# Attention on one core: the two halves of each tile of weighted values are turned by a transpose, then added and divided on VectorE, in place of fp32 products with two stacked identities

## The diff under test

The constant `fold` is gone. `fold` makes one transpose of 128 x 128 for each tile, so that `misc` holds both halves beside each other (128 columns a tile). VectorE adds the two halves of the fold's tiles in one `tensor_reduce` over a strided view of PSUM, writes `x_sum` in SBUF, waits for that, and multiplies from `x_sum` by the inverse row sums.

```diff
--- before.py
+++ after.py
@@ -58,7 +58,6 @@
 for _name, _n in (
     ("ident", P),
     ("ones", P),
-    ("fold", DH),
     ("desc", QT * E),
     ("first", QT),
     ("tokens", QT),
@@ -85,7 +84,6 @@
     p = np.arange(P)[:, None]
     put("ident", np.eye(P))
     put("ones", 1.0)
-    put("fold", p % DH == np.arange(DH)[None])
     put("desc", np.tile(E - np.arange(E), QT)[None])
     put("first", (p == 0) & (np.arange(QT)[None] == 0))
     put("tokens", np.arange(QT)[None] * P + p)
@@ -125,7 +123,6 @@
     SHARED = QT - 1
     MAIN = (QT - 1) * P
     ident = consts[:, 0:P]
-    two_idents = consts[:, _CONST["fold"][0]:_CONST["fold"][1]]
 
 
     k_nat = [sb(f"k_nat{i}", [P, KT, DH]) for i in range(2)]
@@ -149,6 +146,7 @@
     row_inv = sb("row_inv", [P, NT])
     x_pair = sb("x_pair", [P, QT - 1, 2, DH])
     x_rest = sb("x_rest", [P, DH])
+    x_sum = sb("x_sum", [P, 3, DH])
     pad_row = sb("pad_row", [P, ROW])
 
     scores = ctx.enter_context(nc.psum_tensor("scores", [P, NC, 512], F32))
@@ -159,7 +157,7 @@
 
     names = ("kA_loaded kB_loaded qA_loaded qB_loaded vA_loaded vB_loaded cleared pool_step split_done "
              "v_split mid_step mid_split pool_go prep_done prep_evac q_turned q_high q_low scores_done neg_done exp_done turned "
-             "win_loaded win_hi pad_step high_done low_done mid_done av_done acc_evac fold_done fold_evac eps_done inv_done x_stored")
+             "win_loaded win_hi pad_step high_done low_done mid_done av_done acc_evac fold_done fold_summed sum_go fold_evac eps_done inv_done x_stored")
     s = {n: sem("a_" + n) for n in names.split()}
     k_loaded, q_loaded, v_loaded = ([s[c + h + "_loaded"] for h in "AB"] for c in "kqv")
 
@@ -466,8 +464,7 @@
             def fold(g):
 
                 for i, n in enumerate(FOLDS[g]):
-                    mm = nc.tensor.matmul(misc[:, i * DH:(i + 1) * DH], out_t[:, n * P:(n + 1) * P],
-                                          two_idents, start=True, stop=True)
+                    mm = nc.tensor.transpose(misc[:, i * P:(i + 1) * P], out_t[:, n * P:(n + 1) * P], ident)
                 mm.then_inc(s["fold_done"], 1)
 
             def do_extra(j, n, slot, before, after):
@@ -692,15 +689,21 @@
                 if g == 0:
                     dve.wait_ge(s["x_stored"], 48 * pair + 1)
                 dve.wait_ge(s["fold_done"], 4 * pair + g + 1)
+                nc.vector.tensor_reduce(
+                    x_sum[:, 0:len(tiles)],
+                    misc[:, 0:len(tiles) * P].rearrange("p (t h d) -> p t d h", t=len(tiles), h=2), AX.X, ALU.add
+                ).then_inc(s["fold_summed"], 1)
+                dve.wait_ge(s["fold_summed"], 4 * pair + g + 1)
+                dve.sem_inc(s["sum_go"], 1)
                 i = 0
                 if tiles[0] == SHARED:
-                    nc.vector.tensor_scalar(x_rest[:], misc[:, 0:DH], row_inv[:, SHARED:SHARED + 1], None, ALU.mult)
+                    nc.vector.tensor_scalar(x_rest[:], x_sum[:, 0], row_inv[:, SHARED:SHARED + 1], None, ALU.mult)
                     i = 1
                 two = tiles[i:]
                 par = int(two[0] > SHARED)
                 t = two[0] - par * (SHARED + 1)
                 nc.vector.tensor_tensor(
-                    x_pair[:, t:t + 2, par], misc[:, i * DH:(i + 2) * DH].rearrange("p (t d) -> p t d", t=2),
+                    x_pair[:, t:t + 2, par], x_sum[:, i:i + 2],
                     row_inv[:, two[0]:two[0] + 2].unsqueeze(2).to_broadcast([P, 2, DH]), ALU.mult
                 ).then_inc(s["fold_evac"], 1)
```

## What the kernel has to compute

```python
def _attn_ref(q, k, v):                      # q, k, v: [4, 8, 1152, 64]
    B, H, S, D = q.shape
    q_pool = q.reshape(B, H, S // 2, 2, D).mean(axis=3)
    scores = 1.0 / np.sqrt(D) * np.matmul(q_pool, k.transpose(0, 1, 3, 2))
    attn = np.exp(scores - np.max(scores, axis=-1, keepdims=True))
    attn = attn / (np.sum(attn, axis=-1, keepdims=True) + 1e-09)
    return np.matmul(attn, v).astype(np.float32)

def reference(**kwargs):
    attn_out = _attn_ref(**attn_kwargs)
    x = np.ascontiguousarray(attn_out.transpose(0, 2, 1, 3)).reshape(B, S, H * D)
    x = _moe_ref(x=x, **moe_kwargs)
    return _moe2_ref(x=x, **moe2_kwargs)
```

## Where the time went without the edit

| what | value |
|---|---|
| median of three runs | 1181.0 us |
| the profiled execution's own time / its span | 1183.34 us / 1181.7 us |
| TensorE matmul (PE) busy | 1098.2 us, 93% |
| TensorE weight load (PEld) busy | 1015.1 us, 86% |
| VectorE (DVE) busy | 701.6 us, 59% |
| ScalarE (ACT) busy | 595.3 us, 50% |
| GpSimd (POOL) busy | 578.5 us, 49% |
| mean granted TensorE clock | 0.97 |

### One profiled run, no edit

The page is one execution under the profiler, slowest core; times in us unless marked ns, Lnnn a source line. Parts: engine busy times, 40 slices in busy tenths (PEclk is TensorE's granted clock), DMA queues, the critical chain, the costliest instruction groups (busy, mean ns, idle before and its releaser), DMA issues.

```text
span 1181.7 us, 23679 instructions
## 1 busy us (share of the span) xinstructions
PE 1098.2 (93%) x7289; PEld 1015.1 (86%) x7290; DVE 701.6 (59%) x1319; ACT 595.3 (50%) x1168; POOL 578.5 (49%) x739
## 2 busy tenths in 40 slices
PE   5999999999999999999699999999757999799997
PEld 5999999999999999999689999989736787677785
DVE  4878887787878778788544262626613532543522
ACT  4777777777777777777252333324204312522311
POOL 5888888888888888886220010000224400440400
PEclk9999999999999999999798999999868999899999
DMA  6456543345554345543320103010165412430110
GB/s 207 132 150 159 154 130 112 110 141 149 159 148 130 112 109 147 149 119 100 112 71 1 40 31 121 9 67 19 59 211 188 157 36 89 181 121 31 36 45 22
DMA packets 68157, 125.92 MB, mean 107 GB/s; under 512 B 8286, under 2 KB 19678, under 8 KB 68128
## 3 DMA queue, kind: packets, MB, share of 16 engines
q10 hardware_dynamic: 23376, 52.59, 15.1%
q1 hardware_dynamic: 38768, 53.01, 14.8%
q0 software_dynamic: 5984, 19.95, 4.9%
HBM read 69.25 MB, written 57.33 MB: 107 GB/s over the span
## 4 chain that ended last, share of the span: by engine, by line
PE 40%; DVE 4%; DMA 3%; ACT 2%; issue 2%; POOL 0%; DVEq 0%; ACTq 0%; SPq 0%; POOLq 0%
PE second_ps L1679 10%; PE first_ps L1671 8%; PE wide L945 8%; PE tall L945 5%; PE tall L1014 3%; PE smalls L1014 3%; PE ht_ps L1663 1%; DMA w_raw<-moe_w 1%; DMA rows_in<-sorted_tokens 1%; PE xt_ps L1656 1%; DVE spatial_l L1327 1%; DVE val L1321 1%; ACT spatial_h L1181 1%; DVE w_l L1808 1%; PE smalls L1085 1%
## 5 line engine op out<-in xcount | busy, mean ns | idle before, releaser
L667 DVE TENSOR_SCALAR_CACHE_REDUCE probs<-scores 128x1152 f32<-128x1152 f32 x144 | 195.4, 1357 | 84.1 <-PE scores L493 84.0
L493 PE MATMUL scores<-k_t,q_t 128*128 128x384 f32 x960 | 196.4, 342 | 4.0 <-DVE q_t L672 1.9
L640 ACT CAST pt_h<-ring 128x384 fp32r<-128x384 f32 x288 | 138.7, 481 | 95.6 <-PE ring L500 93.5
L500 PE MATMUL ring<-consts,probs 128*128 128x128 f32 x1296 | 180.5, 273 | 0.9 <-DVE pt_l L729 0.9
L602 ACT ACTIVATE probs<-probs,neg_max 128x1152 f32<-128x1152 f32 x144 | 180.8, 1255 | 0.7 <-DVE probs L667 0.7
L518 PE MATMUL acc<-pt_h,v_parts 128*128 128x256 f32 (+1 forms) x576 | 171.4, 319 | 7.3 <-POOL pt_l L350 6.8
L493 PEld LDWEIGHTS scores<-k_t,q_t 128*128 128x128 f32 x960 | 163.0, 189 | 5.5 <-issue 2.3
L518 PE MATMUL acc<-pt_l,v_parts 128*128 128x256 f32 (+1 forms) x576 | 157.5, 295 | 0.0
L500 PEld LDWEIGHTS ring<-consts,probs 128*128 128x128 f32 x1296 | 151.2, 142 | 3.5 <-DVE pt_l L729 2.3
L350 POOL TENSOR_TENSOR pt_l<-mid,pt_h 128x384 fp32r<-128x384 f32 x144 | 145.1, 1008 | 11.8
L729 DVE TENSOR_TENSOR pt_l<-ring,pt_h 128x384 fp32r<-128x384 f32 x288 | 145.6, 547 | 0.0
(11 more groups left out here) (237 smaller groups left out, 2493.1 us busy)
## 6 DMA issues: line engine op xcount, KB each, us to landing
sorted_tokens<-pad_row ACTq DMA_DIRECT2D x16, 2570.0 KB, 12.1
x_and_u<-moe_w POOLq DMA_DIRECT2D x10, 1024.0 KB, 6.0
k_nat<-k SPq DMA_DIRECT2D x32, 288.0 KB, 2.8
v_nat<-v SPq DMA_DIRECT2D x32, 288.0 KB, 5.1
q_nat<-q SPq DMA_DIRECT2D x32, 256.0 KB, 3.0
w_raw<-moe_w ACTq DMA_DIRECT2D x3, 2048.0 KB, 11.3
rows_in<-sorted_tokens SPq DMA_DIRECT2D x23, 257.0 KB, 2.7
x_heads<-x_pair SPq DMA_DIRECT2D x16, 256.0 KB, 2.1
```

Source lines behind the costliest of these rows:

```text
L493: mm = nc.tensor.matmul(scores[:, c, 0:CK], q_t[:, side, n + par], k_t[par][:, c * CK:(c + 1) * CK], start=(i == 0), stop=(i == len(terms) ...
L500: mm = nc.tensor.transpose(ring[c][:, i * P:(i + 1) * P], probs[n % 3][:, c, i * P:(i + 1) * P], ident)
L640: nc.scalar.copy(pt_h[:, 3 * c:3 * c + 3, n * P:(n + 1) * P], ring[c][:, 0:CK].rearrange("p (i r) -> p i r", i=3)).then_inc(s["high_done"], 1)
L667: nc.vector.tensor_scalar(probs[n % 3][:], scores[:, :, 0:CK], -0.5 * DH ** -0.5, None, ALU.mult, ALU.min, accum_out=neg_max[:, n % 3:n % ...
```

## Timing with the edit

The kernel now needs 0.96% more time.

The changed kernel takes 1192.2 us (median of 4 runs, 1190.6 to 1193.7) where the kernel before takes 1180.7 us. The ratio is 1.0096, with a 95% interval of 1.0077 to 1.0114: slower by 11.5 us, where 7.2 us faster was forecast.

The account below looks back on a forecast made before the run. TensorE was taken to bound attention; 0.84 us less 0.3 us gave 0.54 us a pair, 8.6 us over 16 pairs, of which GpSimd takes back perhaps 1 us: 1173.5 us, range 1167 to 1181.5.

Parts of the forecast that it names:

- TensorE sets the pace in attention: Attention, about 27 to 572 us: TensorE's loads and matmuls run almost without a gap, so shortening its stream shortens the kernel.
- The size of that gain, 1.08 us a pair: TensorE's stream in attention: about 0.12 us saved for each of 144 tiles, 17 us in all, 1.08 us a pair.
- 1 us was allowed for: GpSimd, whose pt_l TensorE already awaits for 6.8 us, takes back perhaps 1 us of the gain.
- VectorE's added work, 0.5 us for a fold of two tiles: VectorE's reduction of 256 columns: estimated 0.4 us, 0.5 us with the wait between the two steps.
- For three of the four folds it falls into VectorE's idle time, and TensorE keeps some 0.84 us a pair: Three folds: the added work fits VectorE's idle time before L667, the reading of scores, leaving some 0.84 us a pair.
- The fourth fold: Behind L667, ahead of the copy to mid: its step ends 0.3 us later instead of 0.24 us earlier.
- The way to the other side: Strided PSUM reduction costs over 1 us, every fold overruns VectorE's idle time, 1188 us; chance of slower overall 0.11.

## Review

### Why the prediction was wrong

The change makes TensorE's part of the fold half as long and gives VectorE an addition and a wait. It was forecast at 1173.5 us, 7.2 us faster; it measured 1192.2 us, 11.5 us slower.

The main cause is where VectorE's longer chain stands, not how much work it is. With the addition left out, attention ended 20.0 us earlier than in the changed kernel; and of three folds with the same two tiles, the addition cost a pair nothing in step 6, 0.50 us in step 8 and 0.57 us in step 2 (the fold of three tiles, in step 1, cost 0.26 us). From the last transpose to the end of the division VectorE now takes two instructions, and in steps 2 and 8 others wait for their end. First, in step 2, VectorE does the fold between reading the scores and copying the block `mid` that GpSimd splits. GpSimd then works without a gap for 9.9 us, and TensorE waits for the end of that, before the change (10.7 us in all) and after it (12.3 us), so a pair gets nearly the whole 0.59 us by which the copy comes later: counted from the reading in step 2, the piece that TensorE waits for is ready after 12.74 us instead of 12.19 us. With products put back in this one fold, two of nine tiles, the kernel took 1183.2 us, and attention ended at 571.6 us, where it ended before the change (571.9 us). Second, in step 8, the key transposes need the bank that the fold has used, and wait 0.59 us for the division, 8.9 us in all. With products put back in both folds the kernel took 1181.3 us, the time before the change within its uncertainty (0.9983 to 1.0024).

Point by point:

- TensorE sets the pace in attention, and transposes shorten its stream: right. With the transposes and without the sum attention ended 10.0 us earlier than before the change, and a pair of heads took 0.82 us less.
- The size of that gain, 1.08 us a pair: 0.82 us measured. The load pitches were read rightly; GpSimd, with its gapless stretch in steps 2 to 5, keeps part of it, about 0.26 us a pair or 4 us in all, where 1 us was allowed for.
- VectorE's added work, 0.5 us for a fold of two tiles: the reduction takes 0.42 us, as estimated, and 0.16 us passes to the second step, 0.58 us in all.
- "For three of the four folds it falls into VectorE's idle time, and TensorE keeps some 0.84 us a pair": this step failed. The three folds together lost 0.06 us a pair instead of gaining 0.84 us (steps 6, 8 and 1: -0.11, +0.27 and -0.10 us). The idle time was looked at only as room before the next reading of the scores. The code also lets the key transposes of step 8 wait for the same division; in the trace before, the division ended at 325.02 us and the transposes' loads began at 325.39 us, so 0.37 us was all the room there was. With the bank given back when the reduction is done, the wait vanished and attention ended 2.4 us earlier than in the changed kernel (1189.8 us in all).
- Nothing in the forecast allowed for the division becoming slower. It has both tensor operands in SBUF now, and in step 8 it takes 0.58 us instead of 0.29 us beside a GpSimd instruction. With the sums in PSUM it took 0.29 us, and attention ended 4.1 us earlier than in the changed kernel (1186.0 us in all). The small division of 64 columns in step 1 goes from 0.28 to 0.51 us for the same reason.
- The fourth fold, in step 2, was forecast to end its step 0.3 us later; the two intervals behind it grew by 0.46 us. The sign was right and the size too small: the low parts that VectorE makes behind the copy came 0.59 us later and not 0.5 us, and the slack was overrated, as the transposes that wait for them start 0.12 us behind their end. The step left out GpSimd. Its wait, 0.70 us a pair before the change, would have absorbed a delay of TensorE alone; the later copy to `mid` keeps it from doing so.
- The way to the other side was named as a reduction of over 1 us, at 1188 us. The reduction was as short as expected, and the time still went past it.

A thing that stays open is how the loss outside step 2 divides: the removals overlap, since whatever brings VectorE forward in step 8 lengthens the small division of step 1 (0.79 us with the bank given back earlier). That step 2 costs through the copy and not through the low parts alone is read from the traces; no run moves the copy ahead of the fold. Another new wait, of the fold's own transposes in step 2 for `out_t` from ScalarE, 3.4 us in all, is still there (3.6 us) with products back in steps 2 and 8, where the loss is gone. The extra 1.6 us behind the last reading of scores was read from the trace only; no run isolates it.

### What to carry to other kernels

Work that leaves the busiest engine is gained only if the engine that takes it over has room up to each of its releases: list what waits for that piece of work (the next reader of the bank, the next copy, and behind the copy an engine with a gapless stretch), and read the room before each of them from the timeline, not from the average idle time. If an intermediate goes to SBUF, look at which GpSimd instructions run beside its reader, and keep one operand in PSUM where the bank allows it. And give a bank back after its last read rather than after the last step of the job.

### What the runs showed of the hardware

- A VectorE `tensor_tensor` of 128 columns with both inputs in SBUF took 0.58 us when it started 0.03 us behind a GpSimd instruction of 0.46 us that reads SBUF, and 0.29 us in step 2, where GpSimd was idle, and in step 6, where it started ahead of GpSimd's; with one input in PSUM it took 0.29 us beside the same instruction. A `tensor_scalar` of 64 columns from SBUF took 0.26 us alone and 0.51 to 0.79 us beside GpSimd's 1.42 us subtraction, ending 0.05 us behind it in both kernels looked at. Near the end of attention, beside GpSimd's 1.04 us split of 1024-column weights, one `x_pair` took 1.15 us.
- A `tensor_reduce` over pairs of elements 64 columns apart in PSUM took 0.42 us for 256 columns read and 0.56 us for 384, about the pace of plain reads from PSUM (0.29 us for 128 columns, 0.55 us for 384): the stride cost nothing that could be seen. Between the end of an instruction and the start of the next that waits for it, VectorE was idle for 0.16 us; an `x_pair` that waited for nothing started 0.08 us ahead of the end of the `x_rest` before it.
- A 128 x 128 fp32 transpose holds TensorE's loads for about 0.12 us; the fp32 product of 64 columns that does the same and adds holds them for 0.24 us, as two loads and two matmuls.
